# Routing search of 7+5+5+5+5+5 bits, contiguous id passes, products that only occupy TensorE, and a third token block in banks of its own

**Profile.** One profiled execution on the slowest core, in us unless ns is written; L12 is line 12 of the kernel. 1 busy time (PEld: TensorE's weight loads), 2 busy tenths in 40 slices (PEclk: granted clock), 3 DMA queues, 4 the chain that ended last, 5 costly groups with the idle time before them and its releaser, 6 DMA issues.

```text
span 874.3 us, 17894 instructions
## 1 busy us (share of the span) xinstructions
PE 833.8 (95%) x7240; PEld 801.6 (92%) x7240; DVE 547.0 (63%) x1281; ACT 234.6 (27%) x495; POOL 430.5 (49%) x445
## 2 busy tenths in 40 slices
PE   6989997399999999999999999999999999999997
PEld 5989996289999999999999999999999999999996
DVE  6677677667685768576767676768677522551321
ACT  1323331132232222222222222222222222322222
POOL 5878882440277127712770377037713670477001
PEclk9999998589999999999999999999999999999999
DMA  9988850220121012101310131012101210122000
GB/s 181 221 206 203 212 155 30 88 85 1 37 82 56 28 37 86 51 28 37 91 46 28 37 91 46 28 42 86 46 28 46 76 53 28 55 81 64 1 1 27
DMA packets 94017, 61.72 MB, mean 71 GB/s; under 512 B 79344, under 2 KB 83952, under 8 KB 93936
## 3 DMA queue, kind: packets, MB, share of 16 engines
q0 software_dynamic: 11008, 34.61, 13.0%
q1 hardware_dynamic: 78640, 21.25, 11.1%
q10 hardware_dynamic: 4288, 4.72, 1.5%
HBM read 51.13 MB, written 9.44 MB: 69 GB/s over the span
## 4 chain that ended last, share of the span: by engine, by line
PE 86%; DVE 4%; issue 1%; ACT 1%; POOL 0%; DMA 0%; another core or an unknown queue 0%; ACTq 0%; DVEq 0%; POOLq 0%
PE bank L1602 41%; PE bank L1676 16%; PE bank L1645 12%; PE bank L1398 2%; PE bank L1658 2%; PE bank L1420 2%; PE bank L1409 1%; PE bank L1625 1%; PE bank L1662 1%; PE bank L1379 1%; DVE gs L1181 1%; PE bank L1518 1%; PE bank L1447 1%; PE bank L1458 1%; PE bank L1386 1%
## 5 line engine op out<-in xcount | busy, mean ns | idle before, releaser
L1602 PE MATMUL bank<-act,w_all 128*128 128x384 f32 x1584 | 295.6, 337 | 0.0
L1602 PEld LDWEIGHTS bank<-act,w_all 128*128 128x128 f32 x1584 | 274.9, 188 | 0.0
L1676 PE MATMUL bank<-w_all,gs 128*128 128x384 f32 x864 | 167.7, 337 | 0.4 <-DVE gs L1181 0.3
L593 POOL DMA_INDIRECT wst<-in_moe_w,rows_i x47 | 50.3, 1069 | 236.2 <-DVE rows_i L1053 213.7
L1676 PEld LDWEIGHTS bank<-w_all,gs 128*128 128x128 f32 x864 | 150.2, 188 | 1.0 <-DVE gs L1181 1.0
L610 POOL TENSOR_TENSOR w<-wst,w 128x384 fp32r<-128x384 f32 (+1 forms) x100 | 126.3, 1263 | 40.4 <-ACT w L1324 35.0
L1645 PE MATMUL bank<-hs,w 128*128 128x384 f32 x576 | 114.1, 342 | 0.0
L1181 DVE TENSOR_TENSOR gs<-ga,gs 128x384 fp32r<-128x384 f32 x96 | 72.3, 753 | 56.9 <-ACT gs L1348 56.9
L1178 DVE TENSOR_TENSOR ga<-ga,bank 128x384 f32<-128x384 f32 x96 | 54.0, 562 | 82.9 <-PE bank L1602 71.6
L1348 ACT ACTIVATE gs<-ga 128x384 fp32r<-128x384 f32 x96 | 50.5, 526 | 190.7 <-DVE ga L1178 173.3
L1645 PEld LDWEIGHTS bank<-hs,w 128*128 128x128 f32 x576 | 101.4, 190 | 0.0
(11 more groups left out here) (248 smaller groups left out, 1060.9 us busy)
## 6 DMA issues: line engine op xcount, KB each, us to landing
kt<-in_k SPq DMA_DIRECT2D x24, 192.0 KB, 3.8
rt<-in_r SPq DMA_DIRECT2D x24, 192.0 KB, 4.3
vt<-in_v SPq DMA_DIRECT2D x24, 192.0 KB, 4.5
x_rows<-xs ACTq DMA_DIRECT2D x24, 192.0 KB, 3.2
raw<-in_moe_w_a SPq DMA_DIRECT2D x6, 384.0 KB, 5.1
raw<-in_moe_w_b SPq DMA_DIRECT2D x6, 384.0 KB, 5.3
raw<-in_moe_w_out SPq DMA_DIRECT2D x6, 384.0 KB, 4.4
wst<-in_moe_w,rows_i POOLq DMA_INDIRECT x106
```

Source lines behind the costliest of these rows:

```text
L593: pool.indirect_dma_start(parts_of(m, k)[0], None, w1_rows, bass.IndirectOffsetOnAxis(ap=rows_i[:, k:k + 1], axis=0)).then_inc(landed(m, k ...
L1602: last = pe.matmul(dst, wt(a), mv(b), start=(n == 0 and (a, b) == (0, 0)), stop=(n == len(pairs) - 1 and (a, b) == (1, 0)))
L1676: last = pe.matmul(acc[t][:, 0:D], gs2[:, c % 2, a, t * P:t * P + P], wo2[:, b, c, :], start=(c == 0 and (a, b) == (0, 0)), stop=(c == FFC ...
```

**Starting point.**

| | before |
|---|---|
| median of 3 runs | 872.23 us (871.56 to 872.42) |
| profiled execution | 876.11 us, span 874.3 us |
| TensorE busy | 833.8 us (95%) |
| VectorE / ScalarE / GpSimd busy | 547.0 / 234.6 / 430.5 us |
| chain that ended last | TensorE 86%, VectorE 4%, issue 1%, ScalarE 1% |

**Computes.**

```
# r, k, v: (4, 8, 768, 48) f32
for t in range(S):                                   # linear attention with decay w and bonus u
    cur = einsum('bhd,bhe->bhde', u[None] * k[t], v[t])
    y[t] = einsum('bhd,bhde->bhe', r[t], state + cur)
    state = w * state + einsum('bhd,bhe->bhde', k[t], v[t])
x = y as (3072, 384)
logits = x @ w_gate                                  # 3072 x 8; every expert takes exactly 384 tokens
for (token, expert) in order of falling logit:       # greedy: skip assigned tokens and full experts
    assign token to expert
for e in range(8):
    out[mask_e] = maximum(x[mask_e] @ w1[e], 0) @ w2[e]    # 384 -> 1024 -> 384
return ((out @ w_a) * (out @ w_b)) @ w_out                 # 384 -> 1536 -> 384
```

**Change tried.**

- The search takes digits of 7, 5, 5, 5, 5, 5 bits; masks of rounds after the first come in three parts of eight tiles instead of two; the nearest digit is made by a tensor_tensor with a broadcast operand; one wait of VectorE on its own work goes, and digits and a copy of the last logits move into the rounds.
- After each round's pick TensorE does nine products that nobody reads; others of that kind stand before, between and after the turning of the first tokens.
- The id products read contiguous columns (tile outermost) instead of strided ones.
- For the first expert the third block of 128 tokens is turned into three other banks, and the first two blocks are split before it has come.
- In the attention stage rk is multiplied from TensorE's bank, the late constants are spread over several tiles, and two products change places at the end. In the first expert one weight split of VectorE moves behind a routing sum.

```diff
     TAIL = 4
-    BITS = [6, 5, 5, 5, 5, 6]
+    BITS = [7, 5, 5, 5, 5, 5]
     SHIFTS = [sum(BITS[r + 1:]) for r in range(len(BITS))]
...
         slot_hi = lm[:, :, :].rearrange("p j e -> p (j e)").bitcast(F16)[:, 0:CT * LOWS * NT].rearrange(
-            "p (u j) -> p u j", j=NT)
-        slot_id = onehot_mem[:, 0:CT * LOWS * NT].rearrange("p (u j) -> p u j", j=NT)
+            "p (j u) -> p j u", j=NT)
+        slot_id = onehot_mem[:, 0:CT * LOWS * NT].rearrange("p (j u) -> p j u", j=NT)
         shift = onehot_mem[0:LOW, CT * LOWS * NT:CT * LOWS * NT + 2 * P - LOW]
...
         MASK_PARTS = [[slice(0, 10), slice(10, NT - TAIL), slice(NT - TAIL, NT)]]
-        MASK_PARTS += [[slice(0, 8), slice(8, NT)] for _ in BITS[1:]]
+        MASK_PARTS += [[slice(0, 8), slice(8, 16), slice(16, NT)] for _ in BITS[1:]]
...
         turn_bank = [ring[0], ring[1], route]
+        third_bank = [ring[2], ring[3], acc[2]]
+        TWO, THIRD = slice(0, (CT - 1) * P), slice((CT - 1) * P, CAP)
...
                     dve.wait_ge(diag_done, n - 1)
-                dve.tensor_tensor(rk[:, n % 2, :, :], rs[:, n % 3, :, :], ks[:, n % 2, :, :], ALU.mult
+                dve.tensor_tensor(rk[:, n % 2, :, :], rs[:, n % 3, :, :], pK, ALU.mult
                                   ).then_inc(rk_ready, 1)
...
                 n, lo = js.stop - js.start, {0: LEAST, LAST_ROUND: 0}.get(r, 1) - LEAST
-                settle()
                 dve.tensor_tensor(step_mask(r)[:, js, :].rearrange("p j (c t) -> p j c t", t=2),
...
             dve.wait_ge(late_made, LATE)
+            settle()
             for part in range(2):
...
             top_want(LATE_JS)
+            settle()
             first_masks(0, 2)
-            mark(dve.tensor_copy(logit[:, LATE_JS, :], pLast))
-            for r in range(1, LAST_ROUND):
-                mark(dve.tensor_scalar(digits[r], code[:, 1, :], SHIFTS[r], (1 << BITS[r]) - 1,
-                                       ALU.arith_shift_right, ALU.bitwise_and))
-            mark(dve.tensor_scalar(digits[LAST_ROUND], code[:, 1, :], (1 << BITS[-1]) - 1, None, ALU.bitwise_and))
+
+            def digit(r):
+                if r < LAST_ROUND:
+                    mark(dve.tensor_scalar(digits[r], code[:, 1, :], SHIFTS[r], (1 << BITS[r]) - 1,
+                                           ALU.arith_shift_right, ALU.bitwise_and))
+                else:
+                    mark(dve.tensor_scalar(digits[r], code[:, 1, :], (1 << BITS[r]) - 1, None, ALU.bitwise_and))
+
+            digit(1)
             mark(dve.tensor_scalar(far[:, :], code[:, 2, :], float(1 - LEAST), None, ALU.add))
...
                 if r < LAST_ROUND:
-                    link(0, dve.tensor_scalar(near[:, :, :],
+                    link(0, dve.tensor_tensor(near[:, :, :],
                                               wide.rearrange("p (j o) -> p j o", o=1).to_broadcast([P, NT, 2]),
-                                              hits[:, 0:1], None, ALU.subtract))
-                    for part in range(2):
+                                              hits[:, 0:1].rearrange("p (o t) -> p o t", o=1).to_broadcast([P, NT, 2]),
+                                              ALU.subtract))
+                    for part in range(len(MASK_PARTS[r + 1])):
                         first_masks(r + 1, part)
                     mark(dve.tensor_scalar(far[:, :], wide, hits[:, 0:1], None, ALU.subtract))
+                    if r + 2 <= LAST_ROUND:
+                        digit(r + 2)
+                    if r == 0:
+                        mark(dve.tensor_copy(logit[:, LATE_JS, :], pLast))
...
                                               ALU.mult, ALU.add))
-                link(0, dve.tensor_tensor(slot_hi, code[:, 1, :].rearrange("p (o j) -> p o j", o=1)
-                                          .to_broadcast([P, CT * LOWS, NT]),
-                                          cand_no[:, 0:CT * LOWS].rearrange("p (u o) -> p u o", o=1)
-                                          .to_broadcast([P, CT * LOWS, NT]), ALU.is_equal))
-                dve.tensor_tensor(slot_id, slot_hi, own_id[:, :].rearrange("p (o j) -> p o j", o=1)
-                                  .to_broadcast([P, CT * LOWS, NT]), ALU.mult)
+                link(0, dve.tensor_tensor(slot_hi, code[:, 1, :].rearrange("p (j o) -> p j o", o=1)
+                                          .to_broadcast([P, NT, CT * LOWS]),
+                                          cand_no[:, 0:CT * LOWS].rearrange("p (o u) -> p o u", o=1)
+                                          .to_broadcast([P, NT, CT * LOWS]), ALU.is_equal))
+                dve.tensor_tensor(slot_id, slot_hi, own_id[:, :].rearrange("p (j o) -> p j o", o=1)
+                                  .to_broadcast([P, NT, CT * LOWS]), ALU.mult)
...
+            def lower_first_tokens():
+
+                for c in range(DC):
+                    dve.wait_ge(two_hi, c + 1)
+                    dve.tensor_tensor(act2[:, 1, c, TWO], turn_bank[c][:, TWO], act2[:, 0, c, TWO].bitcast(F32),
+                                      ALU.subtract)
+                for c in range(DC):
+                    dve.wait_ge(xgt_hi, 1 + (c + 1))
+                    dve.tensor_tensor(act2[:, 1, c, THIRD], third_bank[c][:, THIRD], act2[:, 0, c, THIRD].bitcast(F32),
+                                      ALU.subtract).then_inc(xgt_lo, 1)
+
             def lower_hidden(i, f):
...
                     if i == 0 and f in LOWER_AT:
-                        for n in LOWER_AT[f]:
-                            lower_weights(n)
+                        lower_weights(LOWER_AT[f][0])
                     if search and f % 2 == 1:
                         route_sums(i + 1, f // 2)
+                    if i == 0 and f == 1:
+                        lower_weights(LOWER_AT[f][1])
                     if search and f % 2 == 0:
...
             route_keys(1)
-            lower_tokens(0)
+            lower_first_tokens()
             lower_weights(4)
...
                     act.wait_ge(a_done, n - 1)
-                    act.wait_ge(rk_ready, n - 1)
                 act.activation(ks[:, n % 2, :, :], pK, ACT.Copy).then_inc(ks_ready, 1)
...
+            def upper_first_tokens():
+                act.wait_ge(two_turned, 1)
+                for c in range(DC):
+                    act.activation(act2[:, 0, c, TWO], turn_bank[c][:, TWO], ACT.Copy).then_inc(two_hi, 1)
+                for c in range(DC):
+                    act.wait_ge(xg_turned, 1 + (c + 1))
+                    act.activation(act2[:, 0, c, THIRD], third_bank[c][:, THIRD], ACT.Copy).then_inc(xgt_hi, 1)
+
             def upper_weights(m, k):
...
                 upper_weights(0, ORDER_0[n])
-            upper_tokens(0)
+            upper_first_tokens()
             upper_weights(0, ORDER_0[4])
...
                     pe.wait_ge(ks_ready, n)
+                    pe.wait_ge(rk_ready, n)
                 for a in range(PAIRS):
...
             from_state(NT - 1)
-            logits(NT - 4)
             x_turn(NT - 3)
             values(NT - 1)
+            logits(NT - 4)
             x_turn(NT - 2)
+            x_turn(NT - 1)
             logits(NT - 3)
-            x_turn(NT - 1)
             logits(NT - 2)
...
                 for j in range(part * n, part * n + n):
-                    last = pe.matmul(pSlots, slot_lo[:, j, :], slot_id[:, :, j], start=(j == 0), stop=(j == NT - 1))
+                    last = pe.matmul(pSlots, slot_lo[:, j, :], slot_id[:, j, :], start=(j == 0), stop=(j == NT - 1))
                 last.then_inc(ids_done, 1)
...
+            def keep_busy(times):
+
+                for _ in range(times):
+                    pe.matmul(acc[0][:, 0:CAP], wa2[:, 0, 0, 0:P], wa2[:, 0, 0, 0:CAP], start=True, stop=True)
+
             def turn_tokens(m):
...
                 for t in range(CT):
+                    if m == 0 and t:
+                        keep_busy(2)
                     pe.wait_ge(xg_landed[t], m * 16 + 16)
                     for c in range(DC):
-                        last = pe.transpose(turn_bank[c][:, t * P:t * P + P], xg[:, t, c * P:c * P + P], ident[:, :])
+                        into = third_bank[c] if m == 0 and t == CT - 1 else turn_bank[c]
+                        last = pe.transpose(into[:, t * P:t * P + P], xg[:, t, c * P:c * P + P], ident[:, :])
                         if t == CT - 1:
                             last.then_inc(xg_turned, 1)
+                    if m == 0 and t == CT - 2:
+                        last.then_inc(two_turned, 1)
...
                 first_hits(r)
+                for _ in range(IDLE_PRODUCTS):
+                    pe.matmul(acc[1][:, 0:P], ones[:, :], before[:, :], start=True, stop=True)
             first_before()
...
             first_spread()
+            pe.wait_ge(raw_lo, RAW_PIECES)
+            keep_busy(13)
             turn_tokens(0)
+            keep_busy(4)
             first_up(0)
...
 LATE = 6
+IDLE_PRODUCTS = 9
...
```

(22 more changed lines are left out.)

**Forecast.** The prediction took TensorE to bound attention and the steady experts, with gains only between about 140 and 190 us. Its terms summed to 6.6 us, of which it kept 6.2, giving 866.0 us, range 861.5 to 870.5.

**After the run.** Faster: a run takes 0.6% less time than it did.

| | before | after |
|---|---|---|
| median | 871.89 us (871.28 to 872.42) | 866.88 us (865.13 to 867.54) |
| ratio | 1 | 0.994, 95% interval 0.9922 to 0.9957 |
| profiled execution, span | 876.11 us, 874.3 us | 867.54 us, 865.8 us |
| TensorE busy | 833.8 us (95%) | 840.5 us (97%) |

The change takes 5.0 us off. The profiled execution of before was itself 4 us above its median, so its trace is not laid beside the one of after without care: two of its waits, 1.3 us at the end of the id products and 3.0 us of ScalarE before its second activation of the first expert, stand in no other trace of a kernel that is the same in those places, and neither does its lower granted clock of 0.66 from 185 to 190 us.

What follows compares the result with a forecast made beforehand.

Steps and rivals of the forecast that it cites:

- That TensorE is busy in attention without a gap: Attention stage and steady experts: TensorE bounds them without a gap, so the change acts only between about 140 and 190 us.
- The id pass: Search, id products: with contiguous instead of strided columns the pass ends with its masks, about 1.4 us sooner.
- The search: Search rounds: last round about 0.8 us less, first gives back some 0.5, inner rounds 1 us less in all.
- Two blocks split early: First expert: two token blocks are split before the third lands, taking some 0.7 us from the path.
- A warm TensorE: First expert: TensorE enters warm, so its first nine products take 1.56 us instead of 3.22, 1.6 us gained.
- The dip at 185 to 190 us: First expert: the dip at 185 to 190 us shrinks by 1 us.
- The moved weight split: First expert: moving the weight split takes 0.6 us out of a 1.83 us wait.

**Why the prediction came close by luck: three terms wrong one way, a missed stage the other.**

**The main cause.** Two parts of the change make most of the 5.0 us, and a third takes as much as one of them away. Spreading six small GpSimd constants over several tiles of the attention stage, put alone into the kernel before, took it from 871.82 to 868.33 us: 3.5 us. Products that nobody reads, run while TensorE waits for the first expert's tokens, are worth 1.65 us alone in the kernel before (870.49 against 872.14); in the changed kernel, once rk (VectorE's product of the scaled r and k of a tile) is read from SBUF, the working memory, they are worth 2.5 us (863.62 with them, 866.15 without). In the stretch where they act, from the first masks of the search to the first expert's second stage, three pairs of traces show 1.6 to 1.9 us. Multiplying rk from TensorE's bank gives 3.3 us back: with that edit undone the changed kernel takes 863.62 instead of 866.88 us. What is left, 2 to 3 us, lies in the shorter search (0.8 us), the stretch from the eleventh tile to the first masks (0.5 us) and the first expert, in edits that were not run alone. One of these neither the list nor the diff of the change shows: the pieces of the shared matrices are paced over one tile fewer (NT - 5 instead of NT - 4).

In stages, from the trace of a kernel equal to the one before in time (872.38 us, only its id products contiguous) to that of the changed kernel; a tile starts where VectorE scales its r:

| stretch | before | after | difference |
|---|---|---|---|
| attention, second to eighth tile | 29.4 us | 32.9 us | +3.5 |
| eighth to eleventh tile | 19.7 us | 15.6 us | -4.1 |
| from there to the first masks | 80.4 us | 79.9 us | -0.5 |
| first masks to the weights' row numbers | 17.0 us | 16.2 us | -0.8 |
| row numbers to token numbers | 5.5 us | 5.5 us | 0 |
| token numbers to the first expert's first product | 8.9 us | 9.0 us | +0.1 |
| first product to the expert's second stage | 29.5 us | 27.3 us | -2.2 |
| the rest | 666.6 us | 666.4 us | -0.3 |

They add up to the 4.3 us between the two spans, 870.1 and 865.8 us.

**That TensorE is busy in attention without a gap, so that the change can act only between 140 and 190 us: wrong.** The profile before showed the gap: 37.64 us busy in the 40 us from 20 to 60. There one VectorE product with both operands in SBUF took 3.87 instead of 0.80 us, beside GpSimd, which the six constants had put behind and which ran instruction after instruction until 52.43 us. A share of 94% in one stretch of a stage that is otherwise full is a stall with a cause. Both conditions are needed: with the constants together but rk read from the bank, and with rk from SBUF but the constants spread, the three tiles take 15.6 instead of 19.7 us. The Trainium skill, "SBUF — State Buffer", section "Who interferes with whom", says that a VectorE instruction with two SBUF inputs contends with a GpSimd instruction that reads SBUF, and that one with at most one SBUF input, outside the two-port modes, does not. The traces agree: with the constants still together but rk read from the bank, it took 0.69 us in all 24 tiles beside the same GpSimd work. With rk from SBUF and the constants spread it was GpSimd's turn to wait (1.46 us instead of 1.00).

**That rk from the bank is harmless: missed.** The prediction puts no term on it. It brings a new wait, TensorE's next turn of the keys for VectorE's rk. In the steady part it costs nothing; in the second tile it costs 0.71 us, and then TensorE's rise to full speed, read from the times of its products, mostly comes one round of scores later. From the second to the eighth tile three of the four traces with rk from the bank show 32.7 to 33.1 us and the fourth 30.7; the six with rk from SBUF show 28.8 to 30.0. In the kernel before the edit alone is worth 0.5 us (871.28 against 871.82): it removes the same 4.1 us as the constants, gives 3.3 back (32.7 instead of 29.4 us for those first tiles), and in its trace loses another 1.0 us in the eleventh tile, with no releaser that the profile shows.

**The id pass, 1.4 us: wrong.** The strided columns cost nothing. The end of the pass at 2.39 us, which I put down to the stride, was that of one execution; three other traces with strided columns end their 24 products in 1.1 us, and the contiguous pass alone measured 872.38 against 872.14 us. I compared per-product times of two groups in the chain, while the group's own busy time was 1.06 us; the rest was not the products' work.

**The search, about 1.3 us in all: right in kind, mis-sized.** It measured 0.8 us. The step that failed is that the unread products after each round fit into the gaps: the clock stays at 0.50 through the search, nine of them take 1.07 us, and the counts start behind them instead of behind the masks. An inner round takes 2.24 us, after 2.30 in the kernel before, and 2.06 without the nine products: the 0.2 us a round that the prediction gave it were there and were spent on them. Without them the search is 1.6 us shorter than before, 15.4 instead of 17.0 us.

**Two blocks split early, 0.7 us: not seen.** From the token numbers to the first product it takes 9.0 us after and 8.9 before. VectorE's split of the two blocks began at 170.73 us, 0.6 us after the turning of the third block had begun, because the splits of weights and the keys of the next search stand ahead of it in VectorE's order. This part was not run alone, and the other traces with the early split have 8.2 to 8.7 us, those without it 8.6 to 8.9, so that a few tenths are not ruled out.

**A warm TensorE (at its higher clock when the first expert starts), 1.6 us: right.** The first nine products went from 3.22 to 1.80 us and the clock stands at 1.00 from there on. The sum was 1.65 us in the kernel before and 2.5 us in the changed one. The Trainium skill, "TensorE: Matmul & The Clock Gate", section "What's actually happening", describes a clock that follows how busy TensorE has been, at 1.2 or 2.4 GHz. The granted clock at the tokens agrees: it is 0.50 before those products and 1.00 behind them. The search does not show it as plainly, since from 148 to 152 us the records have TensorE busy for 3.73 of 4 us and the clock stays at 0.50.

**The dip at 185 to 190 us, 1 us: not there.** The granted clock of 0.66 followed ScalarE's wait of 3.0 us in the profiled execution of before. In the trace with nothing changed but the id products, and in all others, it stands at 1.00 in that stretch, with the unread products or without them.

**The moved weight split, 0.6 us of a 1.83 us wait: about right, for another reason.** The 1.83 us hung on that same wait of ScalarE; in the three other traces of kernels with the old order and without the unread products TensorE does not wait for the sum of the routing at all. With the unread products added and the old order kept it waits 0.53 us, because it gets there sooner; in the changed kernel, where one of the two splits stands behind that sum, the wait is gone. From the first product to the second stage it takes 27.9 us with the products and the old order and 27.3 with both. The move was not run alone, so its worth is read from these traces only.

So the number was near by luck (866.0 against 866.88): terms of 2.4 us, the id pass and the dip, did not exist, another 0.7 us was not seen, and the attention stage, which I had written off, gained 4.6 us and lost 3.5.

**What to carry to other kernels.**

Before a stage is called full, look for the one stretch in which it is not: a single VectorE product of 3.87 us among 23 of at most 1.15 cost 4.1 us, more than all that was gained in the search (0.8 us). A wait that is free in the steady state can cost at the start of a stage, where the engines fill up, so an edit is read there too. And a price read from one profiled execution is checked against that execution's own time: this one was 4 us above the median, and two of the predicted terms, the id pass and the dip of the clock, were nothing but that.

**What the runs showed of the hardware that I had not expected.**

- VectorE's product with two SBUF operands, 128x512, did not get in between GpSimd's back-to-back instructions: it began at 49.12 us, 0.3 us into one of them, and ended at 52.99, after two more had come and gone. That GpSimd had no pause does not explain it by itself: with the constants spread GpSimd ran without one from 47.44 to 57.19 us, and there the same product came 0.6 us into the same instruction and got through in 0.81 us, while GpSimd's next took 1.46 instead of 1.00. What decides between the two was not tried.
- With the wait for rk, TensorE's products in the first tiles come to full speed at one of two places: the 16 score products near 20 us take 2.08 us in the changed kernel and 1.16 us (at 18.8 us) in the one without the products at the tokens, with the same code up to there. The records of the granted clock show 1.00 for both. The kernel before with the rk edit alone shows two groups of times about 2.6 us apart, nine executions and three. Why an execution falls into one or the other stays open.
- Nine unread products per round did not bring the clock up in the search (0.50 from 148 to 165 us, TensorE busy 3.73 of 4 us from 148 to 152 in the records). At the tokens 13 larger ones took 4.53 us, from 163.07 on; the clock was 0.50 until 168 us and 1.00 from 169 on, with the turning of a block and two more such products between.
